# Attention and two feed-forward layers on one core: loads at other chunks, the first batch's softmax and pair 8 in another order

## The edit

SyncE: `load_w_in2(4)` goes ahead of the loop over chunks 124 to 143, `load_w_in2(5)` and `(6)` to chunks 130 and 134 (from 133 and 138), and the four blocks of x from chunks 125 and 126 to 126 and 128. Batch 0's softmax: VectorE does max, subtraction, sum and norm of the second half earlier among the `minus_plain` and two pieces of M, ScalarE casts `w_out` chunks 0 to 3 later and runs `exp1(2)` and `exp1(3)` one by one between the tanh, and TensorE runs five warming matmuls behind `plain(3)` and the two halves of `scores1(1, ...)` around `plain(7)`. The two halves of `scores2(2)` and `scores2(3)` are put around half of chunk 3. In pairs 4 to 8 ScalarE casts the odd `w_out` chunk behind the fourth tanh instead of ahead of the first. In pair 7 `back2(3)` goes right behind `add_pair`. In pair 8 two quarters more of chunk 12 stand between P1 and U2B, and none directly ahead of P4.

```diff
@@ -537,24 +537,24 @@

             store_left(NPAIRS - 1)
+            sp.wait_ge(p4_done, NPAIRS - PLAIN)
+            load_w_in2(4)
             for gc in range(SECOND_TAIL, NS1):
                 next_w_out(gc)
                 j = (gc - SECOND_TAIL) // 2 + 2
                 if gc % 2 == 1 and j < PF:
                     load_left(j)
-                if gc in (SECOND_TAIL + 1, SECOND_TAIL + 2):
-                    sp.wait_ge(p4_done, NPAIRS - PLAIN)
-                    for i in ((0, 3), (2, 1))[gc - SECOND_TAIL - 1]:
+                if gc in (126, 128):
+                    for i in ((0, 3), (2, 1))[gc // 2 - 63]:
                         load_x_block(0, i)
                 if gc == 129:
                     store_x(B - 1)
-                    load_w_in2(4)
-                if gc == 133:
+                if gc == 130:
                     sp.wait_ge(low_done, 2 * NPAIRS)
                     for i in range(4):
                         sp.wait_ge(left_out[i], 16 * NPAIRS // 4)
                     load_w_in2(5)
-                if gc == 138:
+                if gc == 134:
                     load_w_in2(6)

             for q in range(PF):
@@ -851,11 +851,19 @@
                 prod(C11, 0, 0, True, True).then_inc(p1_done, 1)
                 second_d(a, 0)
                 pe.wait_ge(p1_moved, k + 1)
+
+                if p == PF:
+                    second_d(a, 1)
+                    prod(C11, 1, 1, False, True).then_inc(c11_done, 1)
+                    second_d(a, 2)
                 pe.wait_ge(mb_ready, 4 * n + 3 + p % 2)
                 pe.wait_ge(at_ready, 3 * b + 2)
                 prod(U2B, 4, 5, False, True).then_inc(u2_done, 1)
-                prod(C11, 1, 1, False, True).then_inc(c11_done, 1)
-                second_d(a, 1)
+                if p == PF:
+                    second_d(a, 3)
+                else:
+                    prod(C11, 1, 1, False, True).then_inc(c11_done, 1)
+                    second_d(a, 1)
                 pe.wait_ge(u2_moved, k + 1)
                 wait(pe, p5_copied, k)
                 side_free(p - 1, P5)
@@ -863,8 +871,9 @@
                 prod(U3B, 5, 6, False, True).then_inc(p7_done, 1)
                 pe.wait_ge(at_ready, 3 * b + 3)
                 prod(U2B, 6, 3, False, True).then_inc(p3_done, 1)
-                second_d(a, 2)
-                second_d(a, 3)
+                if p != PF:
+                    second_d(a, 2)
+                    second_d(a, 3)
                 pe.wait_ge(add_done, 2 * k + 1)
                 prod(U3B, 2, 2, False, True).then_inc(p4_done, 1)
                 side(p)
@@ -895,11 +904,14 @@
             scores2(1)
             pe.wait_ge(turn2_first, 2)
             warm(7, 5)
-            for e in range(2 * PLAIN):
+            for e in range(4):
                 plain(e)
-            pe.wait_ge(m_first, 3)
+            warm(5, 1)
+            plain(4)
+            plain(5)
+            plain(6)
             scores1(1, 0)
-            pe.wait_ge(m_first, 5)
+            plain(7)
             scores1(1, 1)
             for e in range(2 * PLAIN, 3 * PLAIN):
                 plain(e)
@@ -922,8 +934,11 @@
             pe.wait_ge(s1_out, s1_copied(2) + 1)
             packed_t(2)
             packed_t(3)
-            second(3)
+            second_d(3, 0)
+            second_d(3, 1)
             scores2(2)
+            second_d(3, 2)
+            second_d(3, 3)
             pe.wait_ge(mb_ready, 2)
             scores2(3)
             for p in range(PLAIN, NPAIRS):
@@ -1145,25 +1160,27 @@

             tanh_plain(0)
             tanh_plain(1)
-            high_w_out1(0)
-            high_w_out1(1)
             exp2(1)
             tanh_plain(2)
             tanh_plain(3)
-            tanh_plain(4)
-            high_w_out1(2)
-            high_w_out1(3)
+            high_w_out1(0)
+            high_w_out1(1)
+            for e in range(4, 7):
+                tanh_plain(e)
             high2_plain()
-            for e in range(5, 2 * PLAIN):
-                tanh_plain(e)
+            tanh_plain(7)
             copy_s1(1, 0)
             copy_s1(1, 1)
-            for e in range(2 * PLAIN, 3 * PLAIN):
-                tanh_plain(e)
+            high_w_out1(2)
+            tanh_plain(8)
+            high_w_out1(3)
+            tanh_plain(9)
+            exp1(2)
+            tanh_plain(10)
+            exp1(3)
+            tanh_plain(11)
             high_g1(0)
             high_g1(1)
-            exp1(2)
-            exp1(3)
             for e in range(3 * PLAIN, 4 * PLAIN):
                 tanh_plain(e)
             high_g1(2)
@@ -1200,7 +1217,6 @@
                 copy_p5(p)
                 if 2 * p - 1 < FC:
                     high_w_out1(2 * p - 2)
-                    high_w_out1(2 * p - 1)
                 if 1 <= b < B - 1 and q in (1, 4, 7) and 3 * (b - 1) + q // 3 < FC:
                     high_w_out2(3 * (b - 1) + q // 3)
                 if b == 0 and q == 4:
@@ -1221,6 +1237,8 @@
                 if q % 2 == 1 and (p - 1) // 2 + 1 < ROUNDS and p > PLAIN:
                     m_sums((p - 1) // 2 + 1, 1)
                 tanh_pair(p, 3)
+                if 2 * p - 1 < FC:
+                    high_w_out1(2 * p - 1)

                 if q % 2 == 0 and p // 2 + 1 < ROUNDS:
                     m_round(p // 2 + 1)
@@ -1602,7 +1620,6 @@
             softmax2_first()
             turn2(1)
             m_first_pair(1)
-            m_first_pair(2)

             def minus_plain(e):
@@ -1630,20 +1647,20 @@
                 dve.wait_ge(g_done, 4 * p - 1)
                 nc.vector.tensor_tensor(H2[:, 1, :], banks[:, U2B, 0:U1], H5[:, :], ALU.add).then_inc(add_done, 1)

+            max2_(1)
+            sub2(1)
+            m_first_pair(2)
+            m_first_pair(3)
             minus_plain(0)
-            max2_(1)
             minus_plain(1)
-            sub2(1)
-            m_first_pair(3)
+            sum2_(1)
             minus_plain(2)
-            minus_plain(3)
-            sum2_(1)
             norm2(1)
             back2(1)
-            for e in range(4, 7):
+            minus_plain(3)
+            low2_plain()
+            for e in range(4, 8):
                 minus_plain(e)
-            low2_plain()
-            minus_plain(7)
             max1(2)
             max1(3)
             for e in range(2 * PLAIN, 3 * PLAIN):
@@ -1721,6 +1738,8 @@
                 minus_pair(p, 0)
                 low_g1(2 * (p - 1) + 1)
                 add_pair(p)
+                if b == 0 and q == 7:
+                    back2(3)
                 for i in range(1, 4):
                     minus_pair(p, i)

@@ -1729,7 +1748,6 @@
                 if b == 0 and q == 5:
                     sum2_(2)
                 if b == 0 and q == 7:
-                    back2(3)
                     at_mix(1)
                     at_low_part(1, 0)
                 if q % 2 == 0 and p // 2 + 1 < ROUNDS:
```

## What the kernel has to compute

```python
def sm_attn(qq, kk, vv):
    s = scale * qq @ kk.T
    a = exp(s - max(s)); a = a / (sum(a) + 1e-9)
    return a @ vv
packed = sm_attn(p, k, v)          # 32 packed rows per head
x = sm_attn(q, packed, packed)     # back to 576 tokens, heads side by side: 4608 x 512
h = x @ w_in1;  g = h - tanh(h);  x = g @ w_out1
h = x @ w_in2;  g = s * max(h, 0)**2 + b;  out = g @ w_out2
```

## Where the time went without the edit

| what | us |
|---|---|
| median of 3 runs (lowest, highest) | 1442.42 (1441.38, 1445.39) |
| the profiled execution's own time | 1444.66 |
| its span, first to last instruction | 1442.9 |
| PE busy in the span | 1421.9 |
| DVE, ACT, POOL busy | 957.5, 698.1, 43.0 |
| mean granted TensorE clock, share of full | 0.995 |

### One profiled run, no edit

One profiled execution on the slowest core, in us unless ns is written; L12 is line 12 of the kernel. 1 busy time (PEld: TensorE's weight loads), 2 busy tenths in 40 slices (PEclk: granted clock), 3 DMA queues, 4 the chain that ended last, 5 costly groups with the idle time before them and its releaser, 6 DMA issues.

```text
span 1442.9 us, 23036 instructions
## 1 busy us (share of the span) xinstructions
PE 1421.9 (99%) x8404; PEld 1163.5 (81%) x8404; DVE 957.5 (66%) x1718; ACT 698.1 (48%) x1366; POOL 43.0 (3%) x38
## 2 busy tenths in 40 slices
PE   7999999999999999998999999999999999999999
PEld 6777878787887878887898888888888888888887
DVE  6887878787878778774567455854557445754563
ACT  4766666666666666653344223722236223632243
POOL 0221000000000000000000000000000000000000
PEclk9999999999999999999999999999999999999999
DMA  9788878787876856568697644765466644756135
GB/s 344 256 273 260 269 236 273 242 282 241 271 259 219 273 195 226 186 231 300 242 363 269 243 163 180 276 226 226 173 236 233 248 182 166 284 209 252 59 130 190
DMA packets 130814, 338.61 MB, mean 235 GB/s; under 512 B 26000, under 2 KB 47632, under 8 KB 126096
## 3 DMA queue, kind: packets, MB, share of 16 engines
q1 hardware_dynamic: 130560, 337.09, 66.5%
q10 hardware_dynamic: 144, 0.07, 0.0%
HBM read 282.59 MB, written 54.53 MB: 234 GB/s over the span
## 4 chain that ended last, share of the span: by engine, by line
PE 94%; DVE 2%; DMA 2%; issue 1%; ACT 1%; SPq 0%; DVEq 0%; ACTq 0%
PE banks L307 26%; PE banks L308 25%; PE banks L309 25%; PE banks L842 4%; PE banks L844 4%; PE banks L843 4%; PE banks L673 2%; DMA x_operands_wide_raw<-x1T_scratch 1%; PE banks L654 1%; PE banks L632 1%; DMA w_in_raw_last<-w_in 1%; PE banks L688 1%; PE banks L640 0%; DMA w_out_ring<-w_out_parts_scratch 0%; DMA kT<-k_T 0%
## 5 line engine op out<-in xcount | busy, mean ns | idle before, releaser
L307 PE MATMUL banks<-g_high,w_out_ring 128*128 128x512 f32 x1152 | 459.9, 399 | 5.7 <-DVE g_low L1536 3.8
L308 PE MATMUL banks<-g_low,w_out_ring 128*128 128x512 f32 x1152 | 452.3, 393 | 0.0
L309 PE MATMUL banks<-g_high,w_out_ring 128*128 128x512 f32 x1152 | 450.3, 391 | 0.0
L307 PEld LDWEIGHTS banks<-g_high,w_out_ring 128*128 128x128 f32 x1152 | 217.0, 188 | 74.6 <-issue 31.9
L1287 ACT ACTIVATE g<-g,small 128x512 f32<-128x512 f32 x144 | 117.4, 815 | 295.8 <-DVE g L1778 295.1
L309 PEld LDWEIGHTS banks<-g_high,w_out_ring 128*128 128x128 f32 x1152 | 217.1, 188 | 48.0
L308 PEld LDWEIGHTS banks<-g_low,w_out_ring 128*128 128x128 f32 x1152 | 217.3, 189 | 35.0
L307 PE MATMUL banks<-x_operands_wide,w_in_first 128*128 128x512 f32 x448 | 174.3, 389 | 0.0
L308 PE MATMUL banks<-x_operands_wide,w_in_first 128*128 128x512 f32 x448 | 174.3, 389 | 0.0
L309 PE MATMUL banks<-x_operands_wide,w_in_first 128*128 128x512 f32 x448 | 174.3, 389 | 0.0
L1782 DVE TENSOR_TENSOR g_low<-g,g_high 128x512 fp32r<-128x512 f32 x144 | 98.8, 687 | 48.9 <-ACT g_high L1291 48.9
(11 more groups left out here) (190 smaller groups left out, 2078.4 us busy)
## 6 DMA issues: line engine op xcount, KB each, us to landing
w_out_ring<-w_out_parts_scratch SPq DMA_DIRECT2D x272, 512.0 KB, 4.3
w_in_first<-w_in_operands_scratch SPq DMA_DIRECT2D x28, 1792.0 KB, 7.2
w_in_ring<-w_in SPq DMA_DIRECT2D x32, 1024.0 KB, 7.9
kT<-k_T SPq DMA_DIRECT2D x16, 576.0 KB, 6.4
qT<-q_T SPq DMA_DIRECT2D x16, 576.0 KB, 7.7
x1T_scratch<-out_store SPq DMA_DIRECT2D x9, 1024.0 KB, 5.7
v_rows<-v_rows SPq DMA_DIRECT2D x8, 1024.0 KB, 6.6
w_out_parts_scratch<-w_out_ring SPq DMA_DIRECT2D x16, 512.0 KB, 5.1
```

What stands on the lines that cost most here:

```text
L307: nc.tensor.matmul(out, high, rhigh, start=first, stop=False)
L308: nc.tensor.matmul(out, high, rlow, start=False, stop=False)
L309: return nc.tensor.matmul(out, low, rhigh, start=False, stop=last)
```

## Expected

TensorE works nearly all of the span, so its waits and half clock were counted as losses; gains 3.1 + 0 + 3.2 + 1.6 = 7.9 us off the median 1442.42 gave 1434.5, range 1428 to 1438.5 (8 in 10).

## Measured

Run time stayed within half a per cent, down by 0.46%.

| | us |
|---|---|
| kernel before, median of 7 runs | 1442.42 (1441.33 to 1445.39) |
| changed kernel, median of 7 runs | 1436.67 (1434.22 to 1437.14) |
| changed kernel, profiled execution | 1435.06, its span 1433.3 |
| ratio of changed to before | 0.9954, 95% interval 0.9942 to 0.9965 |

The changed kernel is faster by 5.75 us on these medians, 5.0 to 8.4 by the interval. The two profiled executions lie further apart, by 9.6 us. Where those are can be read from the trace of after in the views used before.

What follows compares the result with a forecast made beforehand.

Steps and rivals of the forecast that it cites:

- A: Batch 0, up to 37.75 us: loss 5.8 us, of which 2.7 stays in short waits; gain 3.1, bounds 1.4 to 4.4.
- the split: scores2(2) between quarters of chunk 3: the 0.8 us wait at pair 4 gets cover but reappears behind scores2(3); gain 0.
- B: Around pair 8, 99 to 110 us: loss 4.9 us, of which 1.7 stays; gain 3.2, bounds 1.5 to 4.9.
- C: Behind the last batch, 667 to 685 us: loses 7.2; a 2.9 DMA wait and 2.7 half clock stay; gain 1.6.
- The tail did not clear: Rival: DMAs land faster, chunk 134's wait falls below 1.3 us, C gives 7.2, time 1428.9 us; chance 0.25.
- The clock stayed up in A and in B: Rival: half clock still falls in A or B; one fall costs 1.7 us, two 3.4; 1436.2 to 1437.9; chance not stated.
- Nothing was hidden: Rival: chain limited elsewhere, A and B bring a third each, tail as forecast, 1438.7 us; chance 0.05.
- no landing was so late: Rival, slower: every landing in the tail's fuller queue takes D longer, gain 7.9 - 3D, 1448 us at 4.5; chance 0.03.

Runs made afterwards that it cites:

- the two that alter it: Changed kernel with chunk quarter 3 of pair 8 back between P3 and P4, ratio 0.9949; changed kernel with odd w_out casts back ahead of the tanh, ratio 0.9956.
- the last two versions: Changed kernel with ring loads of chunks 134 to 136 ahead of the store of x, 0.9927; the same with x blocks at chunk 126 and chunk 3 whole, 0.9912.
- three ring loads first: Changed kernel with ring loads of chunks 134 and 135 ahead of load_left(4), 136 behind it, all ahead of the store of x and load_w_in2(5); 1432.88 us, ratio 0.9927.
- casts back: Changed kernel with both casts of w_out chunks back ahead of every pair's tanh on ScalarE; ratio 0.9956.
- P4's cover: Changed kernel with chunk quarter 3 of pair 8 back between P3 and P4, none between U2B and P5; ratio 0.9949.
- the last version: Three ring loads first, plus all four blocks of x loaded at chunk 126 and chunk 3 whole again; 1430.39 us, ratio to before 0.9912.

## Looking back

### Why the prediction was right

The forecast was 1434.5 with 1428 to 1438.5 as its range, and faster. The median is 1436.67, within 1431.5 to 1437, the forecast's own range, too. By steps:

**The sum.** 7.9 us were forecast; the traces differ by 9.6, the medians by 5.75. With the kernel in question (before or after) run again, the places give: A 3.3 (mean of four traces with the old order, -0.6, against ten with the new, -4.0), the split -0.4, B 2.7 (-1.0 of four, -3.7 of eight without the two that alter it), C 2.0 (+0.8 of four, -1.1 of seven). In all 7.6, beside 3.1, 0, 3.2 and 1.6. That is closer to 7.9 than either the pair of first traces or the first medians, and it lies in both timed intervals. In part it is luck: the four steps are off by +0.2, -0.4, -0.5 and +0.4, which cancels. So do errors within them. Against the same first trace of before that the forecast used, the new orders got 4.0 in A and 3.7 in B. What stayed was thus put 0.9 and 0.5 too high, and the loss of a typical execution, read from that one trace, 0.6 and 1.0 too high. In C both were too low, by 0.5 and 0.8. Over all runs, 65 of before and 12 of after, though not on the same chips throughout, the means are 1443.6 and 1436.2. The median of 1442.42 from which the forecast subtracted lies 1.2 below the first of them; that is about half of the 2.2 us by which 1434.5 missed.

**A: forecast 3.1, measured 3.3.** `low2_plain` ended at 31.1, not 32.0: VectorE's first piece of M was done at 23.3 in the trace of after, where I had 24.1 from the trace of before, and from there it took 7.8 us, where I had added up 7.9. `plain(8)` did not wait. In the other three traces of the old order, too, the two pieces of M began 0.6 to 1.2 earlier than in the first (22.86, 22.47 and 22.29, against 23.45 in the earlier trace rows), and column A is 0.7 to 1.0 less in all three. I had 2.7 of waits stay. It was less in places (0.58 ahead of `plain(4)` and not 1.2, 0.15 at `plain(7)`), with 0.7 at chunk 0 as before. One number of the working was wrong: the five warming calls are ten matmuls of the fourteen in the earlier trace rows, not five, and took 1.28 us, not 0.65. It cost nothing, since they filled a wait.

**The split: forecast 0, measured -0.4.** The wait of 0.8 reappeared as I said, 0.58 at `move_p1`. What I priced at nothing was two more changes between kinds of tile.

**B: forecast 3.2, measured 2.7.** The waits are the ones named: P1 0.5 (forecast 0.4 to 0.7), P4 0.5 (0.6), none at U2B. P1's comes from VectorE's subtraction beside GpSimd. Timelines of after, VectorE and GpSimd:

```profile
95.39 1.43 DVE L1534 TENSOR_TENSOR probs2T_raw_odd<-probs2T_raw_odd 128x288 f32<-128x288 f32 x1
96.86 0.46 DVE L1536 TENSOR_TENSOR probs2T_raw_odd<-probs2T_raw_odd 128x288 f32<-128x288 f32 x1
```

```profile
94.79 1.72 POOL L606 TENSOR_TENSOR w_out_ring<-w_out_raw,w_out_ring 128x512 fp32r<-128x512 f32 x1 [1.80 <-ACT w_out_ring L1046]
```

1.43 for what takes 0.46 alone is 0.97 (0.9 forecast). The Trainium skill (GPSIMD Engine Reference, Specifications) has this contention, and the rows agree. It is not all of P1's wait: that was 0.2 to 0.3 in the two traces where the first `w_out` chunk came without a wait of ScalarE, and 0.65 in the three where ScalarE stood 0.6 us for it. The term that was too large is the loss removed. I took 1.3 for the copy of scores and 1.7 for the clock from one trace; in four traces the wait was 0.7 on the mean and the clock fell in three.

**C: forecast 1.6, measured 2.0 (2.2 in the first trace).** This is the step with the longest chain of reasoning, and each link held; one size was off, the landing of x, 6.0 us where I took 5.3, and its 0.7 runs through to the end. Less the 7.1 us gained ahead of it, x was to land at 652.9 (VectorE starts at 653.63), `load_left(4)` to be issued at 654.3 (655.00), the ring load at 655.2 (655.86), to take 7.2 us (7.3), and TensorE to wait 2.9 (3.5, then 4.2, 4.1, 4.8, 4.6, 3.5, 4.2). The half clock cost 1.7 us in the first trace and some 2.8 where it lasted 6.8 (TensorE was busy for 5.5 to 5.9 of it). Landing of the x block issued at 647.64, trace of after:

```profile
x_operands_raw<-x1T_scratch SPq DMA_DIRECT2D x1, 256.0 KB, 6.0
```

**The rivals.** The tail did not clear; the last two versions show what it took and that it is worth 4 to 6 us (the 6 with the split undone), where 5.6 was forecast. The clock stayed up in A and in B in all traces with their new orders. (The Trainium skill, TensorE: Matmul & The Clock Gate, The HAM clock gate, makes it hang on how busy TensorE has lately been. The old B agrees: with the same 1.02 and 0.91 it fell in three traces and not in the fourth, in which the wait ahead of them was 0.1.) Nothing was hidden, and no landing was so late that the change would lose.

### What to carry to other kernels

On an engine that issues in order, a DMA's place in the queue is set twice: by what its own issue waits for, and by the bytes put ahead of it. When a load feeds TensorE's next step, look at the whole chain that stands ahead of it on SyncE, and put loads whose condition is already met, and whose data is next, ahead of stores that nobody waits for; moving one load only moved the wait to the next. Price a place from several traces. In this kernel the waits of P1 and U2B that repeat to the hundredth are a chain of compute, and the wait for the copy of scores, which changes, follows a DMA. A clock that falls in one trace is not a loss of every execution.

### What the runs showed of the hardware

- The granted clock in B differed between traces whose waits differ by a few tenths (four traces, so that the waits are the reason is not shown): behind waits of 0.14, 1.02 and 0.91 us it stayed at 2.4 GHz, behind 0.62, 1.02 and 0.91 it fell to 1.2. Single waits of 1.58 (three ring loads first) and 1.94 us (casts back) were not followed by a fall, those of 2.7 us in A in four traces of four were, and so were those of 3.4 to 4.8 us in the tail in twelve of twelve.
- Half clock came for 3.4 or for 6.8 us, with the same code and nearly the same wait: in the tail of the kernel before 6.8 in the first trace and 3.4 in the second (waits of 3.8 and 3.4), and behind a wait of 3.5 us 3.4 in the changed kernel and 6.8 in the one with P4's cover, whose tail is the same.
- The mean granted clock of a run shows this without a trace: before 0.995 to 1.000 (mean 0.9970 of 65 runs), after 0.997 to 0.999 (0.9986 of 12), the last version 1.000 in all four. Of 1443 us that is some 2.2 us less lost to half clock, where I had counted 3.4. The times spread over 7.0 us in the 65 runs before and over 1.4 in the four of the last version, too few to compare closely.
- A ring load of 512 KB behind a 1 MB store took 7.3 to 7.6 us to land; that of chunk 134 took 6.5, 6.0 and 5.6 in the versions that have it ahead of the store. It need not be a store: in the trace of after the load of chunk 133 took 7.9, issued behind `load_left(3)`, a ring load and two blocks of x within 2 us.
